# Dense stage: first group by eight plain products, and token rows split into a ring of three half sets

## The edit

The first group takes the plain eight products: for each step, four weight blocks of g times 512 columns of w_out, three terms each, 12 matmuls of 512 columns in place of 21 of 256. g's sums are then not needed in it; GpSimd forms only w_out's sums (all eight steps of them), which later groups use. w_out is split in three parts: its four plain blocks for the first group, then T1 (into the place of W12, once the step that uses W12 is over), then T3, T2 and T4. ScalarE evacuates the first group's two banks whole. The token rows are split into a ring of three half sets, so the next group's rows are turned in steps 3 and 4, behind that step's `up`. The output buffer now lies in the place of the gathered rows, so a gather waits for the store of the group before.

```diff
+PLAIN = ((G11, 0, 0, 0), (G21, 1, 0, 0), (G12, 0, 2, 2), (G22, 1, 2, 2))
...
-        o_sb = spots(nc, w_at + 3 * SET + 5 * PAIR)("o_sb", [P, GT, D])
+        o_sb = y_sb
...
-        y_hi = put("y_hi", [P, DC, G], F32R)
-        y_lo = put("y_lo", [P, DC, G], F32R)
+        y_hi = [(put_y if r == 2 else put)(f"y_hi{r}", [P, 2, G], F32R) for r in range(3)]
+        y_lo = [(put_y if r == 2 else put)(f"y_lo{r}", [P, 2, G], F32R) for r in range(3)]
...
+        def ring(g, half):
+            return (2 * g + half) % 3
...
 (TensorE)
+            def down_plain(m):
+                r = m % 2
+                pe.wait_ge(glo_done, m + 1)
+                pe.wait_ge(wo_split, m + 1)
+                for a, bank, w, _ in PLAIN:
+                    terms = ((g_hi, wo_hi), (g_hi, wo_lo), (g_lo, wo_hi))
+                    for h, (rows, cols) in enumerate(terms):
+                        op = nc.tensor.matmul(m_ps[:, bank, :, :].rearrange("p h d -> p (h d)"), rows[r][:, a, :],
+                                              cols[m][:, w:w + 2, :].rearrange("p h d -> p (h d)"),
+                                              start=m == 0 and w == 0 and h == 0, stop=m == KP - 1 and w == 2 and h == 2)
+                op.then_inc(g_used, 1)
...
             for step in range(LAST_PAIR):
                 g, m = pair_of(step)
                 if step + DEPTH < LAST_PAIR:
-                    if m == KP - DEPTH:
-                        turn_y(g + 1, 1)
                     up(step + DEPTH)
-                    if m == KP - DEPTH - 1 and g + 1 < GROUPS:
-                        turn_y(g + 1, 0)
-                down(step)
+                if g + 1 < GROUPS and m >= KP - DEPTH - 2 and m < KP - DEPTH:
+                    turn_y(g + 1, m - (KP - DEPTH - 2))
+                if g == 0:
+                    down_plain(m)
+                else:
+                    down(step)
...
 (ScalarE; split_g takes g_raw[:, 0:4] after g_done in the first group, g_raw[:, 1:8] after s_done later)
             def split_w(m):
-                act.wait_ge(*((wo_sum, m + 1) if m < EARLY else (wo_tail, m + 1 - EARLY)))
-                nc.scalar.activation(wo_hi[m][:], wo_raw[m][:], ACT.Identity).then_inc(wo_hi_done, 1)
+                act.wait_ge(wo_in[m], 16)
+                nc.scalar.activation(wo_hi[m][:, 0:4, :], wo_raw[m][:, 0:4, :], ACT.Identity).then_inc(wo_hi_done, 1)
+            def split_t1(m):
+                act.wait_ge(wo_sum, 2 * (m + 1))
+                act.wait_ge(g_used, m + 1)
+                nc.scalar.activation(wo_hi[m][:, T1, :], t1_raw[m][:], ACT.Identity).then_inc(t1_hi_done, 1)
+            def split_t(m):
+                act.wait_ge(t1_split, m + 1)
+                nc.scalar.activation(wo_hi[m][:, T3:T4 + 1, :], wo_raw[m][:, T3:T4 + 1, :], ACT.Identity).then_inc(wo_hi_done, 1)
+            def evac_first():
+                act.wait_ge(g_used, KP)
+                for bank in range(GT):
+                    nc.scalar.activation(o_sb[:, 1 - bank, :], m_ps[:, bank, :, :].rearrange("p h d -> p (h d)"),
+                                         ACT.Identity).then_inc(first_out, 1)
...
+                if step + EARLY < KP:
+                    split_w(step + EARLY)
+                if 0 < step <= KP:
+                    split_t1(step - 1)
+                if KP <= step + EARLY < 2 * KP:
+                    split_t(step + EARLY - KP)
...
 (GpSimd)
+                if g > 1:
+                    pool.wait_ge(o_stored, 16 * (g - 1))
...
+                nc.gpsimd.tensor_tensor(w[:, T3, :], w[:, W22, :], w[:, W12, :], ALU.subtract).then_inc(sum_step, 1)
+                pool.wait_ge(sum_step, 2 * m + 1)
+                nc.gpsimd.tensor_tensor(w[:, T2, :], w[:, T3, :], w[:, W11, :], ALU.add).then_inc(sum_step, 1)
+                pool.wait_ge(sum_step, 2 * m + 2)
+                nc.gpsimd.tensor_tensor(w[:, T4, :], w[:, W21, :], w[:, T2, :], ALU.subtract).then_inc(wo_sum, 1)
+                nc.gpsimd.tensor_tensor(t1_raw[m][:], w[:, W22, :], w[:, T2, :], ALU.subtract).then_inc(wo_sum, 1)
             gather(0)
-            sum_w(2)
-            combine(0)
-            sum_w(3)
-            combine(1)
-            gather(1)
-            for step in range(LAST_PAIR - 2):
+            for m in range(KP):
+                sum_w(m)
+                if m == 1:
+                    gather(1)
+            for step in range(KP, LAST_PAIR):
                 g, m = pair_of(step)
-                if g == 0 and m + 4 < KP:
-                    sum_w(m + 4)
-                combine(step + 2)
-                if m == 0 and 0 < g < GROUPS - 1:
+                combine(step)
+                if m == 2 and g + 1 < GROUPS:
                     gather(g + 1)
...
 (VectorE; its own sum_w(m) for m < EARLY is gone, split_lo takes the same four or seven blocks as split_g)
             def split_w(m):
                 dve.wait_ge(wo_hi_done, m + 1)
-                nc.vector.tensor_tensor(wo_lo[m][:], wo_raw[m][:], wo_hi[m][:].bitcast(F32), ALU.subtract).then_inc(wo_split, 1)
+                dve.wait_ge(wo_sum, 2 * (m + 1))
+                nc.vector.tensor_tensor(wo_lo[m][:, 0:4, :], wo_raw[m][:, 0:4, :], wo_hi[m][:, 0:4, :].bitcast(F32),
+                                        ALU.subtract).then_inc(wo_split, 1)
+            def split_t1(m):
+                dve.wait_ge(t1_hi_done, m + 1)
+                nc.vector.tensor_tensor(wo_lo[m][:, T1, :], t1_raw[m][:], wo_hi[m][:, T1, :].bitcast(F32),
+                                        ALU.subtract).then_inc(t1_split, 1)
+            def split_t(m):
+                dve.wait_ge(wo_hi_done, KP + m + 1)
+                at = slice(T3, T4 + 1)
+                nc.vector.tensor_tensor(wo_lo[m][:, at, :], wo_raw[m][:, at, :], wo_hi[m][:, at, :].bitcast(F32),
+                                        ALU.subtract).then_inc(wo_split, 1)
...
-                if g + 1 < GROUPS and m == KP - DEPTH - 1:
-                    split_y(g + 1, 0)
+                if g + 1 < GROUPS and m >= KP - DEPTH - 2 and m < KP - DEPTH:
+                    split_y(g + 1, m - (KP - DEPTH - 2))
```

More of the change, by code:

```diff
@@ L1579 @@
             (S4, W22, 3, 0))
+PLAIN = ((G11, 0, 0, 0), (G21, 1, 0, 0), (G12, 0, 2, 2), (G22, 1, 2, 2))
 POSTS = 7
+RING_Y = 6
 BANK_FREE = (2, 3, 6, 7)
@@ L1604, in dense @@
                   for m, at in enumerate(pair_at)]
+        t1_raw = [nc.alloc_sbuf_tensor_at(f"t1_raw{m}", [P, HALF_D], F32, offset=at + T3 * HALF_D * 4)
+                  for m, at in enumerate(pair_at)]
         y_sb = spots(nc, w_at + SET + 2 * PAIR)("y_sb", [P, GT, D])
-        o_sb = spots(nc, w_at + 3 * SET + 5 * PAIR)("o_sb", [P, GT, D])
+        o_sb = y_sb
+        put_y = spots(nc, w_at + 3 * SET + 5 * PAIR)
         put = spots(nc, free_at + PAIR)
-        y_hi = put("y_hi", [P, DC, G], F32R)
-        y_lo = put("y_lo", [P, DC, G], F32R)
+        y_hi = [(put_y if r == 2 else put)(f"y_hi{r}", [P, 2, G], F32R) for r in range(3)]
+        y_lo = [(put_y if r == 2 else put)(f"y_lo{r}", [P, 2, G], F32R) for r in range(3)]
         mag = put("mag", [P, 2 * G])
@@ L1625, in dense @@
         wo_sum = sem("wo_sum")
-        wo_tail = sem("wo_tail")
-        wo_step = sem("wo_step")
-        tail_step = sem("tail_step")
         wo_hi_done = sem("wo_hi_done")
         wo_split = sem("wo_split")
+        t1_hi_done = sem("t1_hi_done")
+        t1_split = sem("t1_split")
+        first_out = sem("first_out")
         gathered = [sem(f"gathered{r}") for r in range(2)]
@@ L1640, in dense @@
         bias_set = sem("bias_set")
-        zero_set = sem("zero_set_d")
         curve_step = sem("curve_step")
@@ L1662, in turned, with posts_of @@
             return hd_ps[2][:].rearrange("p (c t) -> p c t", c=2) if g == 0 and half else yt_ps[:]
+        def ring(g, half):
+            return (2 * g + half) % 3
+        def posts_of(g):
+            return POSTS * g
         def pair_of(step):
@@ L1680, in _ @@
                 b, j = g * GT // FULL, g * GT % FULL
-                sp.wait_ge(post_step, POSTS * (g + 1))
+                if g == 0:
+                    sp.wait_ge(first_out, GT)
+                else:
+                    sp.wait_ge(post_step, posts_of(g))
                 whole = out[b * S:b * S + FULL * P, :].rearrange("(p j) d -> p j d", j=FULL)
                 sp.dma_start(whole[:, j:j + GT, :], o_sb[:]).then_inc(o_stored, 16)
-            sp.wait_ge(post_step, POSTS * GROUPS)
+            sp.wait_ge(post_step, posts_of(GROUPS - 1))
             for b in range(B):
@@ L1717, in up @@
                         cols = slice(f * P, (f + 1) * P)
+                        r = ring(g, c // 2)
                         for h, (w, y) in enumerate(((wi_hi, y_hi), (wi_hi, y_lo), (wi_lo, y_hi))):
-                            op = nc.tensor.matmul(hd_ps[step % DEPTH][:, k * G:(k + 1) * G], w[:, c, cols], y[:, c, :],
+                            op = nc.tensor.matmul(hd_ps[step % DEPTH][:, k * G:(k + 1) * G], w[:, c, cols], y[r][:, c % 2, :],
```

(91 more changed lines are left out.)

## The program it belongs to

```python
def _moe2_ref(x, w_in, w_out) -> np.ndarray:
    h = x @ w_in
    g = h - np.tanh(h)
    return (g @ w_out).astype(np.float32)
```

## The kernel as it stood

| what | us |
|---|---|
| time before, median of 3 runs | 1080.39 (1080.22 to 1080.68) |
| the profiled execution, its own time / its span | 1078.11 / 1076.3 |
| TensorE busy, 632 to 711 us of the span (the first group) | 59.59 of 79 |
| VectorE / ScalarE / GpSimd busy, same stretch | 58.83 / 46.62 / 53.03 |
| TensorE busy, 800 to 845 us (one later group) | 43.19 of 45 |
| VectorE / ScalarE / GpSimd busy, same stretch | 35.37 / 28.11 / 19.99 |
| granted TensorE clock, 665 to 670 / 690 to 695 / 695 to 700 | 0.66 / 0.50 / 0.86 |
| granted TensorE clock, 741 to 751 / 751 to 761 | 0.84 / 1.00 |
| first and last start of the `down` matmuls (line 1738) | 648.1 / 1068.3 |
| first evacuation of m_ps (line 1809) starts | 710.7 |

### Its profile

How to read it: one execution, slowest core, us unless ns; L and a number is a source line. 1 busy time by engine, 2 the same in 40 slices (tenths; PEclk the granted TensorE clock), 3 DMA queues, 4 the chain that set the end, 5 groups by cost and what they waited for, 6 DMA issues and landing times. The chain is left out here.

```text
span 1076.3 us, 20629 instructions
## 1 busy us (share of the span) xinstructions
PE 978.8 (91%) x6912; PEld 907.9 (84%) x6913; DVE 656.2 (61%) x1119; ACT 586.0 (54%) x1131; POOL 614.9 (57%) x539
## 2 busy tenths in 40 slices
PE   3999999999997899999999957599999999999995
PEld 2889899998996788888888756599999999999994
DVE  5677777777777741111111156787877878778774
ACT  2677777777776542222222245656656666666652
POOL 2998888788710269299775039553444434444442
PEclk8799999999999799999999969899999999999998
DMA  8767575565822555234530050010101001010000
GB/s 245 192 191 190 170 187 173 157 171 168 282 68 67 214 187 186 79 118 137 157 106 22 22 186 20 1 41 1 40 5 37 31 11 40 1 41 29 12 21 19
DMA packets 55946, 108.34 MB, mean 101 GB/s; under 512 B 17984, under 2 KB 23616, under 8 KB 53568
## 3 DMA queue, kind: packets, MB, share of 16 engines
q1 hardware_dynamic: 49088, 89.93, 28.3%
q0 software_dynamic: 3440, 11.27, 3.3%
q10 hardware_dynamic: 3344, 6.13, 1.6%
HBM read 61.89 MB, written 17.03 MB: 73 GB/s over the span
## 5 line engine op out<-in xcount | busy, mean ns | idle before, releaser
L1719 PE MATMUL hd_ps<-y_hi,w_hi 128*128 128x256 f32 x576 | 164.3, 285 | 1.8 <-DVE g_raw L1914 1.0
L1855 POOL TENSOR_TENSOR g_raw<-g_raw 128x128 f32<-128x128 f32 x72 | 44.1, 613 | 211.6 <-DVE g_raw L1914 211.2
L1719 PE MATMUL hd_ps<-y_lo,w_hi 128*128 128x256 f32 x576 | 162.1, 281 | 0.0
L1719 PE MATMUL hd_ps<-y_hi,w_lo 128*128 128x256 f32 x576 | 162.0, 281 | 0.0
L1738 PE MATMUL m_ps<-wo_hi,g_hi 128*128 128x256 f32 x504 | 144.5, 287 | 14.8 <-DVE g_lo L1921 14.8
L1738 PE MATMUL m_ps<-wo_hi,g_lo 128*128 128x256 f32 x504 | 142.8, 283 | 0.0
L1738 PE MATMUL m_ps<-wo_lo,g_hi 128*128 128x256 f32 x504 | 142.4, 282 | 0.0
L1796 ACT ACTIVATE g_hi<-g_raw 128x896 fp32r<-128x896 f32 x72 | 68.7, 954 | 117.0 <-POOL g_raw L1860 117.0
L1040 DVE TENSOR_REDUCE neg_max<-ps 128x1 f32<-128x576 f32 x144 | 108.1, 751 | 29.2 <-PE ps L586 26.6
L1056 DVE TENSOR_TENSOR pt_lo<-ps,pt_hi 128x512 fp32r<-128x512 f32 x144 | 99.3, 690 | 43.0 <-ACT pt_hi L803 41.3
L803 ACT ACTIVATE pt_hi<-ps 128x512 fp32r<-128x512 f32 x144 | 87.0, 604 | 59.6 <-PE ps L633 58.1
(11 more groups left out here) (254 smaller groups left out, 2559.5 us busy)
## 6 DMA issues: line engine op xcount, KB each, us to landing
k_st<-qk_split SPq DMA_DIRECT2D x64, 288.0 KB, 4.5
raw_qk<-in_qk SPq DMA_DIRECT2D x14, 1152.0 KB, 5.2
w_stage<-in_w SPq DMA_DIRECT2D x28, 512.0 KB, 3.7
q_st<-qk_split SPq DMA_DIRECT2D x60, 144.0 KB, 3.3
y_rows<-y_row ACTq DMA_DIRECT2D x20, 256.0 KB, 2.2
raw_v<-in_v SPq DMA_DIRECT2D x32, 128.0 KB, 2.2
w_stage<-in_w_in SPq DMA_DIRECT2D x8, 512.0 KB, 3.8
wo_raw<-in_w_out SPq DMA_DIRECT2D x8, 512.0 KB, 5.3
```

What stands on the lines that cost most here:

```text
L1719: op = nc.tensor.matmul(hd_ps[step % DEPTH][:, k * G:(k + 1) * G], w[:, c, cols], y[:, c, :], start=c == 0 and k == 0 and h == 0, stop=c = ...
L1855: nc.gpsimd.tensor_tensor(g[:, S1, :], g[:, G21, :], g[:, G22, :], ALU.add).then_inc(sum_step, 1)
```

## A guess before measuring

TensorE was taken to bound the later groups, and GpSimd's two sets of sums to hold up the first. From 1080.4 us, less 18 (first group), 11.5 (later waits) and 1.5 (clock), came 1049 us, range 1042 to 1060.

## Timing with the edit

Faster: a run takes 1.7% less time than it did.

The changed kernel takes 1061.7 us (median, 1059.43 to 1063.93) against 1080.54 us before on the same chip: ratio 0.9826, 95% interval 0.9803 to 0.9848. It is faster by 18.8 us. The prediction was 1049 us with a range of 1042 to 1060, so the time lies 1.7 us above the range and the gain is 60% of the one forecast.

The account below looks back on a forecast made before the run.

Parts of the forecast that it names:

- The first group: First group of the dense stage: plain products free TensorE of waits and slow clock, 18 us less.
- 3.5 us of slow clock: First group: clock drops to 0.66 and 0.50 that followed TensorE's long waits go too, about 3.5 us.
- 1 us for the wider matmuls: First group: the wide matmuls of the plain products cost TensorE about 1 us more over the group.
- 3 us of waits left: First group: TensorE almost packed after the change, with 3 us of waits remaining.
- The reason given: First group: GpSimd serves w_out's sums and g's sums, every step waits for both in turn; TensorE stands still 18.8 us.
- The later groups: Groups after the first: ring removes seven waits for next rows' lo parts, 12.9 us; some return; 11.5 us counted.
- The 1.5 us for the clock: Later groups: 1.5 us gained from the slow clock at 741 to 751 us.
- The second group: Second group: VectorE and ScalarE have less slack and also split T2 to T4; some waits return, no separate size.
- The prediction's 13 us for the ring: Later groups: the ring's gain, 11.5 us of waits for the next rows' lo parts and 1.5 us of slow clock.
- The way to slower: First group: GpSimd's sums gate w_out's plain split, about 9 us a step; held gathers undo ring's gain; 1084 us; slower 0.03.
- the gathers: Output buffer in the gathered rows' place: the gather's wait for the store should be over before it matters; no size.

## Review

### Why the prediction was partly right and in the end wrong

**The first group: right, in size too.** It was put at 18 us less: 18.8 us of waits and 3.5 us of slow clock gone, 1 us for the wider matmuls and 3 us of waits left. It fell from 80.44 to 61.68 us, 18.8 less, with 3.1 us of waits left. This is the main cause of the measured outcome, 18.8 us less in all: with g's sums out of its chain the first group gave all of it, and second to ninth group together went from 358.0 to 358.9 us. With the plain first group alone, the ring undone, the group took 63.06 us.

The reason given was that GpSimd formed sums of w_out and sums of g in turn and every step waited for both. The trace of before shows that, and beside it a second chain of the same length that the reason leaves out. One step of the first group, from g to the next g:

```profile
667.52 0.68 DVE L1914 TENSOR_TENSOR g_raw<-hd_ps,curve 128x512 f32<-128x512 f32 x1
...
670.81 0.74 POOL L1867 TENSOR_TENSOR wo_raw<-wo_raw 128x256 f32<-128x256 f32 x1
...
673.45 2.33 DVE L1947 TENSOR_TENSOR wo_lo<-wo_raw,wo_hi 128x1792 fp32r<-128x1792 f32 x1
673.97 2.40 POOL L1873 TENSOR_TENSOR wo_raw<-wo_raw 128x256 f32<-128x256 f32 x1
...
675.70 0.68 DVE L1914 TENSOR_TENSOR g_raw<-hd_ps,curve 128x512 f32<-128x512 f32 x1
```

GpSimd works without a gap from 668.27 to 676.37 us. VectorE comes round in the same 8.18 us: g, GpSimd's four sums of g, ScalarE's hi part, VectorE's lo part and then its 2.33 us split of w_out before the next g. g's sums stand in both chains, so taking them out shortens both; the plain step also cut that split to 1.2 us. No run took the two apart. The size came out right in part by luck. The 12 wide matmuls took 2.75 to 2.88 us a step against 2.48 for the 21 narrow ones, about 2.4 us over the group where 1 was counted; TensorE's busy time still fell by 1.7 us (57.90 against 59.59), so the faster clock gave back about 4 us (an estimate from these numbers) where 3.5 was counted.

**The later groups: the step that failed.** It read: the ring removes seven waits for the next rows' lo parts, 12.9 us; some come back as waits for g; count 11.5 us, and 1.5 us for the clock. Measured: 2.2 us over the third to eighth group, and the eight together lost 0.9 us. The 1.5 us for the clock did not come either: in the second group TensorE waited 2.29 us for the next rows' lo parts, and the clock then stood at 0.66 (725 to 730 us). TensorE's wait was taken for the limit, since TensorE was busy 43.19 of 45 us. But a second resource was just as long: the loop in which VectorE takes g, GpSimd forms four sums, ScalarE makes the hi part, VectorE the lo part and then takes the next g. One turn of it takes 5.37 us, TensorE's step 5.21 us. So most of what was removed where TensorE turns the rows came back at the next `up`, 8.2 us of waits for the same lo parts. Three runs show the loop to be the limit:

- with a third of w_in's product left out, 8 of 24 matmuls a step, the kernel took 1060.9 us (one run) against 1061.7: TensorE could save nothing;
- with one 0.46 us sum on GpSimd done twice in 64 steps it took 1091.6 us (one run): the added work went on the time in full, though GpSimd stands idle 43% of the span;
- with VectorE's split of the next rows moved from before to behind the taking of g, so out of the loop and beside GpSimd's sums, it took 1053.8 us and a later group 43.6 us in place of 44.6. TensorE is then busy 43.21 of the 43.63 us of such a group: nearly all of what the loop cost is gone.

The trace of before had it to see: in its later groups the takings of g stood 5.08 to 5.39 us apart in steps with nothing put in, on either side of TensorE's 5.21 us, and each began where the lo part of the g before ended:

```profile
814.38 0.68 DVE L1914 TENSOR_TENSOR g_raw<-hd_ps,curve 128x512 f32<-128x512 f32 x1
...
818.73 1.09 DVE L1921 TENSOR_TENSOR g_lo<-g_raw,g_hi 128x896 fp32r<-128x896 f32 x1 [1.30 <-ACT g_hi L1796]
819.74 0.68 DVE L1914 TENSOR_TENSOR g_raw<-hd_ps,curve 128x512 f32<-128x512 f32 x1
```

A share of busy time doesn't show this (VectorE 35 of 45 us, GpSimd 20 of 45). The Trainium skill, Perfetto Trace Analysis, section Identifying the Most-Contended Engine, says to optimise the engine with the highest occupancy first, and to judge TensorE's room by its weight loads' busy share and its rate of arithmetic, not by the matmuls' busy share. The prediction went by the matmuls, 43.19 of 45 us; the weight loads, 42.82 of 45, point the same way. This case's runs differ from the first rule: the limit of the later groups was a loop through three engines with 44 to 79% occupancy each, and the engine at 96% was not it.

**The second group: a cost seen but not priced.** The prediction said that VectorE and ScalarE have less slack there, and gave it no number. It went from 46.87 to 49.47 us, 4.8 us above a later one. VectorE's splits of w_out's sums, 0.95 us each, stood in the loop in six of its steps (turns of 6.2 to 6.8 us). With them moved behind the taking of g the group took 46.4 us, less than before the change; the kernel's time, 1059.6 us, can't be told from 1061.7 by its interval.

**The parts one by one.** With the plain first group alone, ring undone, the kernel took 1068.95 us (ratio 0.9908). So the ring was worth some 9 us in the timed runs and 5.8 us between the two profiled executions, more than the 2.2 us by which the third to eighth group fell against before; 1.4 us of it is TensorE's turning of rows in the first group, and part is a clock that fell in two of six later groups after TensorE's waits of 1.84 and 2.15 us. The rest has no trace and is open. The prediction's 13 us for the ring were to come from the length of the later groups against before, and that length did not fall, since the second group's splits took back what the ring gave.

**The way to slower** (GpSimd's sums of w_out gate the plain split at 9 us a step, 1084 us) did not happen: the first group's steps took 5.5 to 6.5 us on TensorE. Of the gathers, said to be done before they matter, the trace shows one wait of TensorE for gathered rows, 1.0 us in the second group.

### What to carry to other kernels

Before counting an engine's wait as gain, look for a loop through the other engines' in-order queues and measure one turn of it: the distance from one instruction to the same one in the next step, where nothing else stands between. If it isn't clearly shorter than the waiting engine's own step, the wait moves and doesn't go. In such a loop the place of a side task in a queue counts as much as its length. Before the instruction that starts the next turn, the 0.68 us row split cost the loop 0.6 us (5.98 against 5.37); behind it, it ran beside other engines' work, and moving both splits of each group gave about 6 us in all.

### What the runs showed of the hardware that was not expected

- GpSimd's 128x128 sum takes 0.46 us alone and mostly 0.8 to 0.9 us when it is long. The long ones run beside a VectorE operation whose inputs are both in SBUF (in the changed kernel, curve by curve at 808.84 beside the sum at 809.00; with the split of w_out moved behind the taking of g, that split, at 721.69, makes it 1.10 us). Beside VectorE's split of rows, with one input in PSUM, the sum stayed at 0.46 us (812.87, with the row split moved). The Trainium skill, SBUF — State Buffer, section "SBUF: two separate sides", says that a VectorE operation with two SBUF inputs and a GpSimd operation that reads SBUF exclude each other on a shared port pair for a whole instruction. The traces agree with 0.46 against 0.84 us: the sum at 809.00 ends 0.32 us after VectorE's operation, which ends at 809.52. In the loop this costs about 0.3 us a turn: with nothing put in, turns in which one of the four sums is long take 5.08 to 5.18 us, those with two long ones 5.37.
- The 24 matmuls of `up` take 2.73 us in groups that don't use the third half set of the ring, and 2.79 to 2.82 us in those that do, in the changed kernel and in the one with the late row split alike. That half set lies apart from the other two in SBUF. Whether its place is the cause wasn't tried.
- With the ring undone, waits of 1.84 and 2.15 us on TensorE in the later groups were followed by a granted clock of 0.50 for some 3 us (about 861 to 864 and 953 to 956 us, the lower of its two levels, 1.2 GHz), at 1.4 to 1.7 us a group (46.33 and 46.65 us against 44.9). Waits of 1.65 to 1.79 us in the other groups of that execution, and one of 1.83 us in the kernel before, were not. In the microseconds ahead of these waits TensorE was busy without a gap, in the groups with the fall and in those without (5.00 of 5 us at 853 to 858, 3.00 of 3 at 810 to 813). What decides it stays open.
